# Expert token rows loaded as 32-column squares and turned by VectorE instead of TensorE, in an attention and two-layer MoE kernel

## What was changed

The rows of a tile are no longer loaded as rows. Eight transfers for a full tile (four for each half of its rows), and four for a half tile, bring them as squares: columns k*128 to k*128+127 of row m*32+b go to partition k*32+b. VectorE's transpose then turns each block of 32x32 within its 32 partitions and writes `x_st`, in which partition k*32+a holds column k*128+c*32+a; w1 is loaded in four transfers so that its rows lie in the same order. ScalarE copies `x_st` to `x_gt`, TensorE turns nothing. The payload goes from the bins straight to `pay` in two transfers. VectorE turns the tile i+2 in the slot of tile i, in the loops between scaling the result and the router scores. SyncE loads a tile once the tile before it has been turned.

```diff
+    AHEAD_X = 2
+    SQ = 32
+    SQS = P // SQ
+    X_DMAS = 16 * (2 * SQS + 2)
...
-        x_g = sb("x_g", [P, ROW])
-        x_g1 = sb("x_g1", [P, ROW])
+        x_g = sb("x_g", [P, KC, P])
+        x_g1 = sb("x_g1", [P, KC, P])
+        x_st = sb("x_st", [P, KC, P])
...
         def load_w(eng, at):
-            eng.dma_start(w1_bufs[at % BUFS].rearrange("p (c f) -> p c f", c=KC),
-                          W1[at // E][at % E].rearrange("(c p) f -> p c f", p=P)).then_inc(w1_ld[at % BUFS], 16)
+            for k in range(SQS):
+                rows = slice(k * P, (k + 1) * P)
+                eng.dma_start(w1_bufs[at % BUFS][k * SQ:(k + 1) * SQ, :].rearrange("p (c f) -> p c f", c=KC),
+                              W1[at // E][at % E][rows, :].rearrange("(c a) f -> a c f", a=SQ))\
+                    .then_inc(w1_ld[at % BUFS], 16)
...
+        def square_rows(rows):
+            return rows.rearrange("(m b) f -> b m f", b=SQ)
...
                 def load_x(at, low, high):
-                    sp.wait_ge(L.xt, at + FIRST)
-                    sp.dma_start(x_g[0:UNIT, :], low).then_inc(L.x_ld, 16)
-                    sp.dma_start(x_g[UNIT:P, :], high).then_inc(L.x_ld, 16)
+                    sp.wait_ge(L.t1, at)
+                    for k in range(SQS):
+                        cols = slice(k * P, (k + 1) * P)
+                        sp.dma_start(x_g[k * SQ:(k + 1) * SQ, 0:2, :], square_rows(low[:, cols])).then_inc(L.x_ld, 16)
+                        sp.dma_start(x_g[k * SQ:(k + 1) * SQ, 2:4, :], square_rows(high[:, cols])).then_inc(L.x_ld, 16)
+                    load_pay(at, low, high)
+
+                def load_half(at, low):
+                    sp.wait_ge(L.t1, at)
+                    for k in range(SQS):
+                        sp.dma_start(x_g[k * SQ:(k + 1) * SQ, 0:2, :], square_rows(low[:, k * P:(k + 1) * P]))\
+                            .then_inc(L.x_ld, 32)
+                    load_pay(at, low, src[ZERO:ZERO + UNIT, :])
+
+                def load_pay(at, low, high):
+                    row = pay[:, bass.ds(at + 1, 1), :].rearrange("p o c -> p (o c)")
+                    sp.dma_start(row[0:UNIT, :], low[:, DM:]).then_inc(L.x_ld, 16)
+                    sp.dma_start(row[UNIT:P, :], high[:, DM:]).then_inc(L.x_ld, 16)
...
-            def x_copy(L, i, rows, bank):
+            def x_copy(L, i):
                 act.wait_ge(L.t1, i + 1)
                 act.wait_ge(L.mm1, MARKS * i + FIRST)
-                nc.scalar.activation(pay[:, bass.ds(i + 1, 1), :].rearrange("p o c -> p (o c)"), rows[:, DM:], ACT.Copy)
-                nc.scalar.activation(x_gt[:, :, :].rearrange("p c t -> p (c t)"), bank[:, :],
-                                     ACT.Copy).then_inc(L.xt, 1)
+                nc.scalar.activation(x_gt[:, :, :].rearrange("p c t -> p (c t)"),
+                                     x_st[:, :, :].rearrange("p c t -> p (c t)"), ACT.Copy).then_inc(L.xt, 1)
...
+            def squares_turned(rows):
+                return V.transpose(x_st[:, :, :].rearrange("p c (m b) -> p c m b", b=SQ),
+                                   rows[:, :, :].rearrange("p m (c a) -> p c m a", a=SQ))
...
+            def x_turn(L, i):
+                dve.wait_ge(L.x_ld, rows_of(i))
+                dve.wait_ge(L.xt, i + FIRST)
+                squares_turned(x_g).then_inc(L.t1, 1)
...
                     y_of(i)
                     if between is not None:
                         between()
+                    if not isinstance(i, int):
+                        x_turn(L, i + AHEAD_X)
                     if n == 0:
                         next_scores(i)
+                    if isinstance(i, int):
+                        x_turn(L, i + AHEAD_X)
...
-            def x_tr(L, i, rows, bank):
-                pe.wait_ge(L.xt, i + FIRST)
-                transposes(bank, rows[:, 0:DM]).then_inc(L.t1, 1)
-
-            def next_x(L, i):
-                pe.wait_ge(L.x_ld, rows_of(i))
-                x_tr(L, i, x_g, banks[5])
...
                     with pe.Fori(start, mid) as i:
                         first_full(L, i, w1)
-                        next_x(L, i + 1)
                         second_full(L, i, w2)
...
                     with pe.Fori(mid, end) as i:
                         first_half(i, w1)
                         h_turn(i, 0)
-                        next_x(L, i + 1)
                         h_turn(i, 1)
                         second_half(i, w2, e)
```

More of the change, by code:

```diff
@@ L60, in attention_moe_moe @@
     LATE = 3
+    AHEAD_X = 2
     TILES = 40 + EARLY
     BUFS = 3
+    SQ = 32
+    SQS = P // SQ
+    W1_DMAS = 16 * SQS
+    X_DMAS = 16 * (2 * SQS + 2)
+    TILE_DMAS = 16 * (SQS + 1)
     GROUP = 3
@@ L174, in attention_moe_moe @@
         none = sb("none", [P, ROW])
-        pay = sb("pay", [P, TILES + 2, ROW - DM])
+        pay = sb("pay", [P, TILES + NT + 2, ROW - DM])
         e_sum = sb("e_sum", [P, 1])
@@ L636, in load_w2, with early_tiles @@
                           W2[at // E][at % E].rearrange("(c p) d -> p c d", p=P)).then_inc(w2_ld[at % BUFS], 16)
[L638 to L642, removed]
+        def early_tiles(pool, n, first_pay=1):
+            for e, (rows, at) in enumerate(((x_g, first_pay), (x_g1, EARLY))):
+                for k in range(SQS):
+                    pool.dma_start(rows[k * SQ:(k + 1) * SQ, :, :],
+                                   square_rows(bins[n][e * CAP:e * CAP + P, k * P:(k + 1) * P])).then_inc(x_tile[n], 16)
+                pool.dma_start(pay[:, bass.ds(at, 1), :].rearrange("p o c -> p (o c)"),
+                               bins[n][e * CAP:e * CAP + P, DM:]).then_inc(x_tile[n], 16)
+            pool.wait_ge(x_tile[n], EARLY * TILE_DMAS)
+        def square_rows(rows):
+            return rows.rearrange("(m b) f -> b m f", b=SQ)
         def rows_of(i):
-            return 32 * (i - EARLY) + 32
+            return X_DMAS * (i - EARLY) + X_DMAS
         def fill_bin(eng, n, e, landed_sem):
@@ L721, in load_x @@
                 def load_x(at, low, high):
-                    sp.wait_ge(L.xt, at + FIRST)
-                    sp.dma_start(x_g[0:UNIT, :], low).then_inc(L.x_ld, 16)
-                    sp.dma_start(x_g[UNIT:P, :], high).then_inc(L.x_ld, 16)
+                    sp.wait_ge(L.t1, at)
[6 more added lines that the diff above has]
+                    sp.wait_ge(L.t1, at)
+                    for k in range(SQS):
+                        sp.dma_start(x_g[k * SQ:(k + 1) * SQ, 0:2, :], square_rows(low[:, k * P:(k + 1) * P]))\
[5 more added lines that the diff above has]
+                    sp.dma_start(row[UNIT:P, :], high[:, DM:]).then_inc(L.x_ld, 16)
                 start = EARLY
-                nothing = src[ZERO:ZERO + UNIT, :]
                 for e in range(E):
@@ L744, in _ @@
                     with sp.Fori(0, halves) as k:
-                        load_x(mid + k, src[bass.ds(half_row + k * UNIT, UNIT), :], nothing)
+                        load_half(mid + k, src[bass.ds(half_row + k * UNIT, UNIT), :])
                     start = entry(sp, n, END, e, EARLY + 2 * e + 2, TILES)
                 if n == 1:
-                    load_x(start, nothing, nothing)
+                    sp.wait_ge(L.t1, start)
+                    for _ in range(AHEAD_X):
+                        sp.sem_inc(L.x_ld, X_DMAS)
         @block.gpsimd
@@ L864, in _ @@
                         bin_row(i)
-                    pool.wait_ge(L.xt, split + (LATE + FIRST))
+                    pool.wait_ge(L.t1, split + LATE)
                     hold_pool()
-                    early_tiles(pool, 1)
-                    pool.sem_inc(L.x_ld, 32)
+                    early_tiles(pool, 1, split + (LATE + 1))
+                    for _ in range(AHEAD_X):
+                        pool.sem_inc(L.x_ld, X_DMAS)
                     for m in range(LATE):
@@ L946, in first_copy @@
             def first_copy():
-                act.wait_ge(x_tile[0], 32)
-                x_copy(layers[0], 0, x_g, banks[6])
+                act.wait_ge(x_tile[0], EARLY * TILE_DMAS)
+                x_copy(layers[0], 0)
             act.wait_ge(s_flag, 1)
@@ L987, in next_copy @@
                 def next_copy(i):
-                    act.wait_ge(L.x_ld, rows_of(i))
-                    x_copy(L, i, x_g, banks[5])
+                    x_copy(L, i)
                 def relu_full(i, pieces=range(PIECES)):
@@ L1041, in _ @@
                     emb_squares(range(1, 2))
-                    x_copy(L, 1, x_g1, banks[6])
+                    x_copy(L, 1)
                     act.sem_inc(L.yt, 1)
@@ L1050, in _ @@
                     relu_full(0)
-                    act.wait_ge(x_tile[1], 32)
-                    x_copy(L, 1, x_g1, banks[5])
+                    act.wait_ge(x_tile[1], EARLY * TILE_DMAS)
+                    x_copy(L, 1)
                     act.sem_inc(L.yt, 1)
@@ L1221, in step, with early_valid, early_turn, early_work @@
                     group_rows(dve, 2 * b + t // (2 * GROUP), t // (2 * GROUP) % 2)
```

(46 more changed lines are left out.)

## What the kernel has to compute

```python
# attention: batch 4, 8 heads, 768 tokens, head size 64; 8 global and 96 local columns, ALiBi-like bias
# x: 3072 tokens x 512.  Layer 0 (E = 8 experts, w1 [8, 512, 1024], w2 [8, 1024, 512]):
logits = x @ w_gate
e_idx = np.argmax(logits, axis=1)
...
eom = 1.0 / (1.0 + np.exp(-(x @ w_output_gate)))
for e in range(E):
    mask = e_idx == e
    h = np.maximum(x[mask] @ w1[e], 0.0)
    ye = h @ w2[e]
    out[mask] = gate_w[mask, None] * eom[mask, e, None] * ye
# Layer 1: the same with other weights, no eom, and a router by cosine:
logits = xn @ en.T / tau          # xn, en: x and expert_emb divided by their norms
```

## Where the time went without the edit

| what | value |
|---|---|
| median of three runs | 1048.29 us |
| span of the profiled execution | 1048.1 us |
| TensorE matmul busy | 1010.3 us (96%) |
| VectorE busy | 600.9 us (57%) |
| ScalarE busy | 345.2 us (33%) |
| GpSimd busy | 190.0 us (18%) |
| granted TensorE clock, 260 to 630 us and 630 to 1040 us | 1.00, 1.00 |
| chain that ended last, share of TensorE | 89% |
| first product, full tiles (L1537): records of 128x128 | 1856 + 832, that is 64 for each of 42 tiles |
| turns of h, half tiles (L1657): records | 84, that is 4 for each of 21 tiles |
| half tiles of layer 0 (L1029, times it waited for their second product) | 11 |
| transfers x_g<-bins, issue to landing, min/median/max | 3.0/3.1/3.2 us |
| TensorE and VectorE busy, 260 to 630 us (layer 0) | 366.94 and 247.93 of 370 us |
| TensorE and VectorE busy, 630 to 1040 us (layer 1) | 402.82 and 156.41 of 410 us |

### Profiler output for the unedited kernel

One profiled execution on the slowest core, in us unless ns is written; L12 is line 12 of the kernel. 1 busy time (PEld: TensorE's weight loads), 2 busy tenths in 40 slices (PEclk: granted clock), 3 DMA queues, 4 the chain that ended last, 5 costly groups with the idle time before them and its releaser, 6 DMA issues.

```text
span 1048.1 us, 24622 instructions
## 1 busy us (share of the span) xinstructions
PE 1010.3 (96%) x6898; PEld 724.4 (69%) x6898; DVE 600.9 (57%) x2649; ACT 345.2 (33%) x1125; POOL 190.0 (18%) x390
## 2 busy tenths in 40 slices
PE   3999999999999999999999999999999999999994
PEld 3888888886766757675767676766757666676772
DVE  5788888875585777577657567524343334333232
ACT  3766666744232232223222222112221213212111
POOL 1022222222121222122222112201110101111011
PEclk9999999999999999999999999999999999999998
DMA  9965656855224615151515151355524235111110
GB/s 173 226 161 144 150 143 153 339 178 196 58 64 166 205 42 190 42 194 52 182 41 195 42 193 42 102 175 205 192 92 151 98 139 193 58 33 35 41 39 15
DMA packets 123517, 134.63 MB, mean 128 GB/s; under 512 B 82220, under 2 KB 82220, under 8 KB 123312
## 3 DMA queue, kind: packets, MB, share of 16 engines
q1 hardware_dynamic: 93408, 54.42, 20.2%
q10 hardware_dynamic: 22368, 57.75, 15.8%
q0 software_dynamic: 7664, 21.56, 5.8%
HBM read 105.55 MB, written 26.92 MB: 126 GB/s over the span
## 4 chain that ended last, share of the span: by engine, by line
PE 89%; DVE 6%; issue 2%; DMA 1%; POOL 0%; ACT 0%; DVEq 0%; SPq 0%; POOLq 0%; ACTq 0%
PE bank L1537 29%; PE bank L1547 27%; PE bank L1434 10%; PE bank L1673 5%; PE bank L1649 5%; PE bank L1476 5%; PE bank L1515 4%; PE bank L1450 2%; DVE k_t L1370 1%; DVE q_t L1370 1%; PE bank L1657 1%; DVE neg_s L1370 1%; PE bank L1596 1%; DMA kv<-in_k_dram 1%; PE bank L1595 1%
## 5 line engine op out<-in xcount | busy, mean ns | idle before, releaser
L1537 PEld LDWEIGHTS bank<-x_gt,w_sb 128*128 128x128 f32 x1856 | 210.3, 192 | 8.1 <-issue 8.1
L1537 PE MATMUL bank<-x_gt,w_sb 128*128 128x128 f32 x1856 | 214.4, 276 | 0.0
L1547 PE MATMUL bank<-w_sb,h_t 128*128 128x512 f32 x464 | 204.4, 592 | 0.7 <-issue 0.7
L781 POOL TENSOR_TENSOR pad_p<-zeros 128x1 f32<-128x1 f32 x159 | 39.5, 249 | 785.1 <-DVE y_two L1344 235.5
L1547 PEld LDWEIGHTS bank<-w_sb,h_t 128*128 128x128 f32 x464 | 85.7, 190 | 97.1 <-issue 97.1
L997 ACT ACTIVATE h_t<-bank 128x256 f32<-128x256 f32 x168 | 62.3, 384 | 267.6 <-PE bank L1537 248.8
L1537 PEld LDWEIGHTS bank<-x_gt,kv 128*128 128x128 f32 x832 | 94.3, 192 | 4.1 <-issue 4.0
L1537 PE MATMUL bank<-x_gt,kv 128*128 128x128 f32 x832 | 95.8, 276 | 0.0
L1547 PE MATMUL bank<-kv,h_t 128*128 128x512 f32 x208 | 91.7, 593 | 0.0
L1339 DVE CAST sidx<-r 128x1 int32<-128x1 f32 x31 | 4.8, 154 | 144.8 <-PE bank L1547 117.3
L1370 DVE CUSTOM_DVE_ANT_0 k_t<-y_two,nbias 128x512 f32<-128x512 f32 x128 | 80.8, 687 | 0.0
(11 more groups left out here) (205 smaller groups left out, 1437.1 us busy)
## 6 DMA issues: line engine op xcount, KB each, us to landing
w_sb<-in_moe_w_dram ACTq DMA_DIRECT2D x18, 2048.0 KB, 8.0
kv<-in_moe_w_dram ACTq DMA_DIRECT2D x8, 2048.0 KB
x_g<-bins SPq DMA_DIRECT2D x120, 133.0 KB
w_sb<-in_moe_w_dram SPq DMA_DIRECT2D x4, 2048.0 KB, 7.6
q_in<-in_q_dram SPq DMA_DIRECT2D x24, 256.0 KB, 3.9
kv<-in_k_dram SPq DMA_DIRECT2D x24, 256.0 KB, 4.4
kv<-in_v_dram SPq DMA_DIRECT2D x24, 256.0 KB, 3.5
kv<-in_moe_w_dram SPq DMA_DIRECT2D x2, 2048.0 KB
```

The costliest lines, as they stand in the source:

```text
L781: return nc.gpsimd.tensor_tensor(pad_p[:, at:at + 1], zeros[:, 0:1], zeros[:, 0:1], ALU.add)
L1537: m_ = T.matmul(banks[k][:, f * P:(f + 1) * P], w1[:, c * FF + at:c * FF + at + P], x_gt[:, c, :], start=(c == 0), stop=(c == KC - 1))
L1547: m_ = T.matmul(banks[4][:, :], h_t[:, c, :], w2[:, c * DM:(c + 1) * DM], start=(c == 0), stop=(c == FC - 1))
```

## Expected

The prediction took TensorE to set the end: 1048.3 us, minus 18 for turns, plus 6.5 for VectorE's turn at layer 0's half tiles, plus 3 for SyncE's loads, about 1040 us, range 1032 to 1050.

## On the chip

The edit cost 1.1% of the run time.

The changed kernel takes 1059.62 us (median of four runs, 1057.15 to 1062.59) against 1048.59 us for the kernel before on the same chip: a ratio of 1.0107, 95% interval 1.0094 to 1.0120. It is 11 us slower, outside the predicted range of 1032 to 1050.

A forecast was written before the change was run, and what follows sets the result against it.

The forecast's parts named there:

- the w1 loads in four pieces: Weight loading in the expert stage: claimed off the path, together with the payload going straight to its table; no time added.
- A full tile gets 0.43 us shorter: TensorE in the expert stage: its turns cost 0.43 us per full tile; over 42 full tiles 18 us go.
- a half tile gains nothing: TensorE at the 21 half tiles: nothing goes, since it still waits for ScalarE's copy of the first h piece.
- VectorE's turn: VectorE turning each tile in 32x32 blocks: estimated at 0.7 us from a 128x512 pass.
- the turn, placed ahead of the router scores: VectorE, layer 0: each of 11 half tiles pays about 0.6 us, 6 to 7 us back.
- SyncE's ten issues for a full tile: SyncE's tile loads: 0.68 us apart, 10.6 us turn to turn with 3.1 us landing, fitting under a full tile's 14.1 us.
- The strongest rival of the prediction: SyncE's square loads: 1.4 us per issue would pace full tiles, about 1195 us; only chance given is slower overall, 0.12.
- the 3 us of SyncE: VectorE waiting 1 us or so for SyncE's loads at half-tile pairs; three pairs in layer 0 cost 3 us.

## Afterwards

### Why the prediction was wrong

**Main cause.** The change loads each expert's first weights (w1) in four transfers that each write only 32 partitions. That makes the weights slow, and token rows and scatters that share the DMA engines with them come late. With layer 1's w1 alone put back into one transfer over 128 partitions (its row order then doesn't match, so layer 1's values are wrong, but the work is the same) the kernel took 1047.2 us, 12.4 us under the 1059.6 us of the changed kernel. The kernel before with w1 alone cut into the four transfers took 1051.6 us, 3 us over its 1048.3, lost at the start of layer 0. Its packets of 4,096 bytes went from 180 to 307 ns with no other part of the change present.

**The step that failed.** The prediction said that the w1 loads in four pieces are off the path, and put them at nothing. It looked at the time until TensorE needs the weights, which is long, and not at what else is in the DMA engines meanwhile. In the changed kernel one turn waited 8.5 us for rows queued with the weights, and TensorE 2.6 us behind it. The same step failed at the start of layer 0: there w1's cut alone raised TensorE's wait from 0.7 to 2.7 us, and in the changed kernel it was 4.6 us; what adds the last 1.9 us stays open. The three transfers more also keep ScalarE from its relu for longer: once TensorE waited 1.9 us for that.

The Trainium skill, "SBUF — State Buffer", section "Door 1: The DMA port swizzle", says that partitions 0 to 31 reach 8 of the 16 ports by which DMA writes SBUF, and gives 189 GB/s for them against 328 for all 128. By that rule w1 would load 1.7 times slower, an estimate; the trace agrees with a median of 11.1 us for an expert's w1 against 6.4, also 1.7 times.

**A term that was missing.** TensorE's clock. The prediction took 2.4 GHz throughout, as in the kernel before. In the changed kernel waits of 1.0 to 4.6 us were accompanied by five drops to 1.2 GHz of 3.4 us each, 1.7 us of work lost each time, 8.5 us in all. Most of this is no price of w1. Two of the five stand behind waits for the router's hot row where two half tiles of layer 0 follow each other, and a third, near 664 us, behind a wait of 1.0 us for the hot row of layer 0's last tile. All three waits and all three drops were also in the profiled run with layer 1's w1 in one transfer; only the drop near 694 us was gone there.

**What was right.** A full tile gets 0.43 us shorter, as forecast (14.55 to 14.12 us), and a half tile gains nothing (0.03 us), since its turns had stood in a wait for ScalarE. VectorE's turn takes 0.702 us where 0.7 was estimated from a pass of the same size. It was forecast that the turn, placed ahead of the router scores, makes TensorE wait 0.6 us at each of the 11 half tiles of layer 0, 6 to 7 us in all. Measured are 6 us: without a wait of 2.9 us near 641 us, which w1 in one transfer removed, TensorE waits 9.5 us for the hot row against 3.4 before. The spread is another: 0.4 to 0.5 us at seven places without a wait before, 1.5 us in place of 0.9 to 1.0 where two half tiles follow each other (three times), and 1.8 in place of 0.7 around the last half tile. With the clock drops behind them these waits took nearly all that the turns saved in layer 0: from the third tile to the last full tile its 18 full tiles saved 7.7 us, and the changed kernel gained only 0.3 us on the kernel before.

**A size that was off.** SyncE's ten issues for a full tile were put at 0.68 us each, 10.6 us from turn to turn with 3.1 us of landing, and 3 us lost where two half tiles follow each other in layer 0. The eight square loads came 0.50 us apart, and at none of the three places did VectorE wait for rows, so the 3 us were not lost there. The landing was off the other way: beside weights in layer 1 the last payload transfer of a tile was issued at 747.93 us, and the turn that waited for it began at 757.65. The strongest rival of the prediction, issues of 1.4 us each and 1195 us, did not occur; the way in which the kernel got slower was on no list.

**What stays open.** w1 of layer 0 couldn't be put back by itself: another row order there changes layer 0's results, with them the routing, and with it the number of tiles. How much the changed kernel would gain with all of w1 fast wasn't measured; taking off the 3 us that the cut cost the kernel before is an estimate and gives 1044 us, 4 us over the forecast. The three clock drops that are not w1's are 5 us, the 3 us of SyncE that were not lost go the other way, and some 2 us stay without a source. How the 12.4 us divide between the partitions that a transfer writes and the number of transfers that ScalarE issues wasn't parted. That VectorE stood still for late instruction fetches at the start of layer 0 was read from the trace and not tested.

### What to carry to other kernels

A change of layout that takes work off the busy engine must be priced at the loads that have to match it: count the partitions that each transfer writes, and the size of its outermost dimension, before and after. A load with a late deadline is still on the path of whatever small transfer shares the DMA engines with it; ask of each wait on a small transfer which large one can be in flight then. Where TensorE hardly ever waited before, price the waits that a change adds in clock as well: here five of them cost 1.7 us each beyond the wait itself.

### What the runs showed of the hardware

- Packets of 4,096 bytes into SBUF took 180 ns when w1 came in one transfer over 128 partitions and 305 ns when it came in four that wrote 32 each; with the engines full this was 394 against 230 GB/s in the same stretch.
- Four transfers whose source had an outermost dimension of 4 kept four or five of 16 DMA engines at work: 26 to 29 us for 2 MB, where one transfer over 128 partitions needed 6.0 to 8.7. Issuing one took ScalarE 1.07 us (median), against 0.46 for the four pieces of 32 partitions, with single issues of up to 5.7 us.
- A 128x512 float32 turn in 32x32 blocks on VectorE took 0.702 us, both sides in SBUF with strided patterns.
- Around or behind waits of 1.0 to 4.6 us TensorE's clock fell to 1.2 GHz for 3.4 us in five places. Waits of 2.6 and 2.9 us elsewhere in the same run left it at 2.4 GHz. A wait of 1.54 us at the same tile left it there in the changed kernel, and was followed by a drop in the run with layer 1's w1 in one transfer.
- An indirect scatter took 5.6 us from its issue to GpSimd's next work when the weights in flight ended 4.6 us behind the issue, and 2.6 us when they ended 0.3 us behind it.
